# Issue order of scores and values in an attention kernel, with shares of VectorE and GpSimd and the opening loads reordered

**Profiler page.** How to read it: one execution, slowest core, us unless ns; L and a number is a source line. 1 busy time by engine, 2 the same in 40 slices (tenths; PEclk the granted TensorE clock), 3 DMA queues, 4 the chain that set the end, 5 groups by cost and what they waited for, 6 DMA issues and landing times.

```text
span 643.9 us, 10659 instructions
## 1 busy us (share of the span) xinstructions
PE 623.9 (97%) x3203; PEld 548.4 (85%) x3203; DVE 412.0 (64%) x733; ACT 393.8 (61%) x604; POOL 355.1 (55%) x271
## 2 busy tenths in 40 slices
PE   8899999999999999999999999999999999999996
PEld 6688999898999998888888888888878889889885
DVE  5586878687878866443335777336777447777682
ACT  3457686778778778544445665446656462767761
POOL 5555696777879686365555444554445814322321
PEclk9699999999999999999999999999999989999999
DMA  7576677777858642344354444463534746999810
GB/s 190 129 160 162 153 197 172 186 189 157 213 124 227 149 134 75 92 129 130 114 149 146 163 130 163 130 226 123 158 117 137 234 166 214 402 397 401 286 54 26
DMA packets 75291, 111.17 MB, mean 173 GB/s; under 512 B 12017, under 2 KB 38987, under 8 KB 75260
## 3 DMA queue, kind: packets, MB, share of 16 engines
q1 hardware_dynamic: 72738, 106.12, 56.1%
q0 software_dynamic: 1600, 3.10, 1.3%
q10 hardware_dynamic: 922, 1.57, 1.1%
HBM read 76.58 MB, written 13.45 MB: 140 GB/s over the span
## 4 chain that ended last, share of the span: by engine, by line
PE 54%; issue 22%; POOL 14%; DVE 4%; ACT 3%; DMA 1%; POOLq 1%; SPq 0%; ACTq 0%; DVEq 0%
PE value_ps L780 12%; POOL wo_lo L1851 7%; PE bank L1030 6%; PE work_ps L729 5%; PE bank L856 5%; POOL wi_lo L1847 4%; PE score_ps L755 4%; PE score_ps L762 4%; PE bank L1070 3%; PE bank L1041 3%; POOL probs_lo L1803 1%; PE bank L1016 1%; DVE half_max L1413 1%; PE bank L867 1%; PE bank L866 1%
## 5 line engine op out<-in xcount | busy, mean ns | idle before, releaser
L1803 POOL TENSOR_TENSOR probs_lo<-probs,probs_hi 128x772 fp32r<-128x772 f32 x60 | 115.0, 1916 | 58.0 <-ACT probs L1153 57.6
L1413 DVE TENSOR_REDUCE half_max<-work_ps 128x1 f32<-128x384 f32 x180 | 97.7, 554 | 26.5 <-PE work_ps L729 22.3
L1146 ACT ACTIVATE probs_hi<-score_ps 128x768 fp32r<-128x768 f32 x96 | 78.0, 812 | 54.2 <-PE score_ps L762 53.7
L1851 POOL TENSOR_TENSOR wo_lo<-raw_rows,wo_hi 128x512 fp32r<-128x512 f32 x48 | 62.2, 1296 | 83.9 <-ACT wo_hi L1222 83.8
L1515 DVE TENSOR_TENSOR gf<-bank,sig 128x512 f32<-128x512 f32 x48 | 33.2, 691 | 97.9 <-ACT sig L1236 97.7
L1236 ACT ACTIVATE sig<-bank 128x512 f32<-128x512 f32 x48 | 28.7, 598 | 101.3 <-PE bank L856 101.3
L1847 POOL TENSOR_TENSOR wi_lo<-raw_rows,wi_hi 128x512 fp32r<-128x512 f32 x48 | 69.7, 1454 | 34.6 <-ACT wi_hi L1174 32.5
L780 PE MATMUL value_ps<-probs_hi,v_hi 128*128 128x386 f32 x192 | 66.5, 346 | 6.3 <-ACT den L1163 3.7
L729 PE MATMUL work_ps<-k_mask,q_mask 76*128 76x384 f32 x184 | 66.1, 363 | 1.6 <-DVE half_max L1413 1.2
L780 PE MATMUL value_ps<-probs_hi,v_lo 128*128 128x386 f32 x192 | 66.1, 344 | 0.0
L780 PE MATMUL value_ps<-probs_lo,v_hi 128*128 128x386 f32 x192 | 66.0, 344 | 0.0
(11 more groups left out here) (237 smaller groups left out, 1444.9 us busy)
## 6 DMA issues: line engine op xcount, KB each, us to landing
w_raw<-in_moe_w SPq DMA_DIRECT2D x8, 2048.0 KB, 13.2
raw_rows<-in_moe_w_in SPq DMA_DIRECT2D x48, 256.0 KB, 2.8
raw_rows<-in_moe_w_out SPq DMA_DIRECT2D x48, 256.0 KB, 2.7
w_raw<-in_moe_w SPq DMA_DIRECT2D x16, 512.0 KB, 3.6
w_more<-in_moe_w SPq DMA_DIRECT2D x4, 2048.0 KB, 13.7
q_hh<-hi_rows SPq DMA_DIRECT2D x30, 192.0 KB, 3.2
expert_rows<-pad_rows SPq DMA_DIRECT2D x19, 257.0 KB, 5.9
raw_q<-in_q SPq DMA_DIRECT2D x8, 384.0 KB, 3.2
```

The costliest lines, as they stand in the source:

```text
L1146: act.activation(probs_hi[s % RING][:, :, 0:HALF], score_ps[s % 2][:, :, 0:HALF], ACT.Exp, scale=float(D) ** -0.5)
L1413: dve.tensor_reduce(half_max[a][:, x, h:h + 1], ps, AX.X, ALU.max).then_inc(work_free, 1)
L1803: pool.tensor_tensor(probs_lo[s % RING][:], full[:], probs_hi[s % RING][:].bitcast(F32), ALU.subtract).then_inc(probs_pool, 1)
L1851: pool.tensor_tensor(wo_lo[:, s, :], raw_out[:, s, :], wo_hi[:, s, :].bitcast(F32), ALU.subtract).then_inc(wo_ready, 1)
```

**Timings so far.**

| what | before |
|---|---|
| time, median of 3 runs (lowest to highest) | 644.15 us (640.8 to 645.86) |
| profiled execution: its own time / its span | 646.16 us / 643.9 us |
| TensorE matmul busy | 623.9 us, 97% |
| VectorE busy | 412.0 us, 64% |
| ScalarE busy | 393.8 us, 61% |
| GpSimd busy | 355.1 us, 55% |
| chain that ended last, share by engine | PE 54%, issue 22%, POOL 14%, DVE 4%, ACT 3% |

**Task.**

```python
B, H, S, D = 2, 8, 768, 64                       # proj: 64 x 6, float32 throughout
q_bits = (einsum('bhsd,dk->bhsk', q, proj) > 0)  # 6 bits: a bucket for each row; k the same
mask = q_bucket[:, :, :, None] == k_bucket[:, :, None, :]
scores = where(mask, (1 / sqrt(D)) * q @ k.T, -1e9)
scores = scores - max(scores, -1)
attn = exp(scores) / (sum(exp(scores), -1) + 1e-09)
attn_out = attn @ v
x = dense(attn_out)                              # 1536 x 512, hidden 2048, silu
out = x + gated_expert(x)                        # 8 experts, hidden 1024
```

**Modification.** The list `SCORES_OF` names the score tiles that each step issues ahead of its values: step 0 issues two, step s issues s+1, step 11 none. The values stay at a lag of two steps, the rings and the score banks keep their number. In the middle pairs VectorE's low parts go from steps 1, 2, 3, 4 to 0, 2, 4, 6, in the last pair from 1, 3, 5, 7, 8, 9, 10, 11 to 0, 2, 4, 5, 6, 8, 10, 11. Places of the interleaved work move; GpSimd's splits of q and k go ahead of its low part in a step. The next q and k are loaded earlier in a pair; at the program's beginning, the order of copies and loads changes, and the masks of k of pair 0 come from the split parts.

```diff
-          (0, 5, 8), (1, 4, 7), (1, 4, 7)]
-LEFT_PLACES = [(1, 4, 7), (0, 6)]
+          (0, 5, 8), (1, 4, 7), (0, 2, 4)]
+LEFT_PLACES = [(2, 6, 10), (0, 6)]
...
-LOW_ON_DVE = (4, 5, 8, 9), (1, 2, 3, 4), (1, 3, 5, 7, 8, 9, 10, 11)
+LOW_ON_DVE = (4, 5, 8, 9), (0, 2, 4, 6), (0, 2, 4, 5, 6, 8, 10, 11)
+SCORES_OF = [[0, 1]] + [[s + 1] for s in range(1, STEPS - 1)] + [[]]
...
+                if after_hp is not None:
+                    load_qk(pair_heads(after_hp, u))
                 spread_parts(p + 1, 1 - u, 1)
                 lay_shift(p + 1, 1 - u, 0)
-                if after_hp is not None:
-                    load_qk(pair_heads(after_hp, u))
...
             load_qk(0, first_in)
-            sp.wait_ge(first_in[1], 16)
-            load_v(0)
             sp.wait_ge(hi_ready, NX)
             for dst, below, j in ((q_hh[0][0], 0, 0), (q_hh[0][0], 1, 0), (k_hl[0][0], 0, 1)):
                 part_to(sp, dst, below, hi_rows, j, 0, score_in[0])
+            sp.wait_ge(lo_ready, 2)
+            part_to(sp, k_hl[0][0], 1, lo_rows, 1, 0, score_in[0])
             sp.wait_ge(lo_ready, NX)
             part_to(sp, q_lm[0][0], 0, lo_rows, 0, 0, score_in[0])
-            part_to(sp, k_hl[0][0], 1, lo_rows, 1, 0, score_in[0])
+            load_v(0)
...
             load_qk(pair_heads(0, 1))
+            parts_to(sp, 0, 1)
...
-                if kind == "J" and isinstance(p, int) and p == 0:
+                if kind == "J" and isinstance(p, int) and p == 0 and x == "q":
...
-                    pe.wait_ge(lo_ready, NX * p + _X.index((x, h)) + 1)
+                    if isinstance(p, int) and p == 0:
+
+                        pe.wait_ge(proj_ready, 1)
+                        pe.wait_ge(lo_ready, h + 1)
+                    else:
+                        pe.wait_ge(lo_ready, NX * p + _X.index((x, h)) + 1)
...
-                    for _ in scores(p, u, s, kind):
-                        place += 1
-                        prepare(place)
+                    for of in SCORES_OF[s]:
+                        for _ in scores(p, u, of, kind):
+                            place += 1
+                            prepare(place)
...
-            fill_values(0)
-            for x, raw in (("q", raw_q), ("k", raw_k)):
+            for x, raw in (("k", raw_k), ("q", raw_q)):
...
+            fill_values(0)
             fill_values(1)
...
+                    if not last and s in LOW_AT[kind]:
+                        split_low(p + 1, "qk"[LOW_AT[kind].index(s)])
                     if s in LOW_ON_POOL[kind]:
                         low_exponentials(p, s, kind)
-                    if not last and s in LOW_AT[kind]:
-                        split_low(p + 1, "qk"[LOW_AT[kind].index(s)])
```

More of the change, by code:

```diff
@@ L708, in prep @@
                 cols = slice(h * HALF, (h + 1) * HALF)
-                if kind == "J" and isinstance(p, int) and p == 0:
+                if kind == "J" and isinstance(p, int) and p == 0 and x == "q":
                     if h == 0:
-                        pe.wait_ge(first_in["qk".index(x)], 16)
-                    raw = raw_q if x == "q" else raw_k
-                    last = pe.matmul(bank[:, 0:HALF], proj_f[:, "qk".index(x), :], raw[:, cols], start=True, stop=True)
+                        pe.wait_ge(first_in[0], 16)
+                    last = pe.matmul(bank[:, 0:HALF], proj_f[:, 0, :], raw_q[:, cols], start=True, stop=True)
                 elif kind == "J":
@@ L791, in pair @@
                         todo = FIRST_TODO[s]
-                        places = [10 * i // len(todo) if s else 4 + 2 * i for i in range(len(todo))]
+                        products = 4 * len(SCORES_OF[s]) + 6
+                        places = [products * i // len(todo) if s else 4 + 2 * i for i in range(len(todo))]
                     else:
@@ L1196, in _ @@
             act.dma_start(ident, const[:, C_ID:C_ID + P]).then_inc(const_in, 16)
+            for x in "qk":
+                act.wait_ge(first_in["qk".index(x)], 16)
+                split_high(0, x)
             for x, raw, own in (("q", raw_q, q_mask[0]), ("k", raw_k, k_mask[0][0])):
-                act.wait_ge(first_in["qk".index(x)], 16)
                 for h in (0, 1):
@@ L1201, in _ @@
                     act.copy(own[0:D, cols], raw[0:D, cols]).then_inc(own_features, 1)
[L1202 to L1205, removed]
             act.wait_ge(work_free, at(0, "J", 0, "k", 1) + 1)
@@ L1209, in _ @@
             query_masks_to(act, 0, first=True)
+            act.wait_ge(hi_ready, NX)
+            features_to(act, 0, 1)
             split_values(0, 0)
-            act.wait_ge(lo_ready, NX)
-            parts_to(act, 0, 1, range(3, 5))
             pair(0, 0, None, kind=FIRST)
```

**Outcome.** The kernel now needs 9.2% more time.

| what | before | after |
|---|---|---|
| time, median of 4 runs each (lowest to highest) | 644.56 us (640.8 to 645.86) | 702.22 us (701.81 to 703.46) |
| ratio after / before, 95% interval | | 1.0916 (1.0877 to 1.0955) |
| span of the profiled execution | 643.9 us | 700.3 us |

The account below looks back on a forecast made before the run. TensorE was taken to bound the attention. Added waits of 27 us in six middle pairs, about 6 in the last and 3 in the first, less 2 for earlier loads, gave 644 + 34 = 678 us, range 655 to 700.

Parts of the forecast that it names:

- the main mechanism: Attention: scores of step s+2 issue in step s+1, while exponentials of s still wait for the values of s-3.
- the sum: Whole kernel: 27 us for six middle pairs, about 6 last pair, about 3 first, 2 given back: 644 + 34 = 678 us.
- The waits, one by one: Middle pair: TensorE waits of 1.1 us after step 0, 2.4 after 2, 1.2 after 4, 1.3 after 6.
- The longest chain: Middle pair, step 2: denominators, split of k, both exponentials and low part end 4.2 us after the previous step's values.
- Their sum: Middle pair: with 1 us around steps 2 and 8, 7 us of waits against 2 before, so 5 us more.
- Why a step needs 2.8 us where VectorE has the low part: Middle pairs: exponentials 1.5 us, handing over some 0.3, about 1.8 us; with VectorE's 0.96 us low part, 2.8 us between step starts.
- the ring of three buffers: Attention: exponentials of s wait for the values of s-3, after the change the end of step s-1.
- VectorE's list: Middle pairs: VectorE's reductions stand ahead of its low part in its list; no separate size given.
- The step that failed: Middle pairs: 5 us more waiting a pair, counted as 4.5, or 27 us for six.
- Pair 0 and the opening: First pair adds about 3 us; earlier loads at the beginning give back 2.
- The last pair: Last pair, with short steps and eight low parts on VectorE: adds about 6 us.
- The range: Whole kernel: 655 to 700 us around 678, with chance 0.86 of being slower by over 1%.

**Why the prediction was wrong.**

Forecast were 678 us, within 655 to 700; 702.22 us were measured. The direction was right and so was the main mechanism. What failed is the price: the sum held little but waits. The half clock that TensorE ran at behind them, and two copies that came late in the opening, were not in it.

- **The main cause, and right.** The change issues the scores of a step one step earlier against the values. TensorE then wants a score bank (one of the two that it writes scores into) back a step earlier than ScalarE's exponentials and VectorE's low part (its subtraction, which reads that bank) can free it. With this lead undone alone the kernel took 659.5 us instead of 702.2, and TensorE's idle time in the six middle pairs fell from 36.3 to 9.6 us; the other edits are left with some 16 us over the kernel before. With the lead kept and VectorE's old steps put back it still took 693.6 us.
- **The waits, one by one: about right.** Forecast were waits of 1.1, 2.4, 1.2 and 1.3 us after steps 0, 2, 4 and 6 of a middle pair; the trace has 0.64, 2.25, 1.07 and 0.99 us as TensorE's idle time. The longest chain (denominators, ScalarE's two copies that split the next k, two exponentials, low part) was put at 4.2 us and took 4.26.
- **Their sum: right in part by luck.** Forecast were 7 us of waits a pair against 2 before, so 5 us more. Measured were 6.04 us of idle time against 1.00, so 5.05 more. Both terms were 1 us too large: the pair that was read had 1.2 us of idle time before, not 2.
- **Why a step needs 2.8 us where VectorE has the low part: wrong reason.** The prediction derived it from the ring of three buffers, which holds exponentials back until the values of three steps before are done. With a fourth buffer for the high parts the exponentials of step 4 ended 2 us earlier, but the low part did not start earlier, and the middle pairs took 225.5 us against 225.4. After steps 0, 4 and 6 VectorE's list ends last, which the prediction had named only in passing: the low part stands behind the reductions and masks of its step, and after step 4 it began 0.03 us after the last of them, 1.5 us after its exponentials. The Trainium skill, "TensorE: Matmul & The Clock Gate", section "Architectural detail: the array is 16× 32×32, not 1× 128×128", says that VectorE's queue is strict first in, first out. This trace agrees: with the low part put first in the list (and four buffers) those waits left, and TensorE waited 1.9 us for reductions instead. After step 2 it is ScalarE's list, as forecast: with the split of k moved behind these exponentials the wait fell by 0.82 us.
- **The step that failed: 5 us a pair, counted as 4.5, so 27 us for six.** Measured: 47.84 us, 7.97 us a pair. The idle time explains 5.05 us of it. The other 2.9 us are busy time, which the sum put at nothing. The larger part is the clock: behind each wait of 2.25 to 2.35 us it was at about half (0.53 in a window of 3.5 us), some 1.6 us a pair or 10 us in six. One pair shows it by itself: in the kernel with two copies of the opening put earlier, the first middle pair had the same waits without the fall, and took 35.85 us with 29.9 us of busy time, against 37.44 and 31.5. The remaining 1.3 us a pair is there with the clock up too (29.9 us against 28.6 before). The records of matmuls that follow a wait are longer (0.62 us for a pair of scores against 0.52); no run took it apart.
- **Pair 0 and the opening: +1 us forecast, +7.5 measured.** Pair 0 was put at +3 us, and the earlier loads were expected to give back 2. The scores of step 0 did start 3 us earlier (15.59 against 18.57 us), but the second head's copies into the mask buffers were issued at 12.4 us instead of 7.2, beside the loads of the next pair, and TensorE waited 5.7 us for them; 3.1 us of waits for VectorE's low parts came later in the pair. Behind the wait the clock was at 0.50 for 11.7 us; before, too, it had been at 0.51 from 20.0 to 30.4 us. With these copies alone put earlier the kernel took 693.6 us, pair 0 ended 8.2 us earlier, and the clock in it did not fall.
- **The last pair: +6 us forecast, +3.0 measured**, too much. The layers behind gave back 1.9 us that were not forecast. In them the clock was at 0.50 for 6.8 us before (525.1 to 531.9) and for 3.4 us after (584.1 to 587.5), which makes up 1.7 of the 1.9 us.
- **The range** ended at 700 us. What carried the time past it is the busy time in the middle pairs, 17.6 us in all, of which the sum had nothing, and the opening, 6.5 us more than forecast.

**What to carry to other kernels.**

Issuing a consumer's input earlier helps only if the buffer that it overwrites comes free earlier too: follow the buffer's last reader back through that engine's whole list, with the work that stands ahead of it in the same step. A wait that is forecast on TensorE should be priced twice, as idle time and as the half clock that can follow it. When a load or copy moves in an opening, look at what it is now queued beside, and at the clock behind the wait.

**What the hardware showed that was not expected.**

- The clock fell to half behind single waits of 2.25 to 2.35 us, in all six middle pairs of the changed kernel, and not in the wait, but 1.3 to 1.5 us after TensorE had started again (1.00 until 147.00 us, the wait ended at 145.84). The length of the wait alone does not decide it. With four buffers for the high parts the fall came within 0.3 us of the end of the same waits. With the opening's two copies put earlier it came about 0.5 us behind five of these waits and not at all behind the first. With the split of k moved, it came as one wait of 1.43 us ended and 1.4 us behind one of 1.63 us, while the other five waits of 1.43 to 1.52 us had none.
- VectorE's normalisation, which reads two tensors from SBUF, comes twice a pair. The first took 1.63 us in the middle pairs of the changed kernel and 0.61 us before. In the changed kernel it starts while GpSimd's low part is running; one middle pair, VectorE and then GpSimd:

```profile
130.19 1.63 DVE L1462 SCALAR_TENSOR_TENSOR xf<-un,rden 128x384 f32<-128x384 f32 x1
```

```profile
129.54 1.86 POOL L1809 TENSOR_TENSOR probs_lo<-probs,probs_hi 128x772 fp32r<-128x772 f32 x1
```

  It ended at 131.82 us, 0.42 us after GpSimd's. The reductions behind it came late, and TensorE's wait of 0.72 us for them, until 132.34, followed. The Trainium skill, "GPSIMD Engine Reference", section "1. Specifications", says that GpSimd's SBUF interfaces are shared with VectorE and that VectorE instructions with two SBUF inputs contend for them. The trace agrees, at 1.0 us a pair; no run tested it apart. Before, the normalisation started just ahead of GpSimd's low part and kept its time, and GpSimd's two low parts took 4.35 us instead of about 3.7:

```profile
109.03 0.61 DVE L1456 SCALAR_TENSOR_TENSOR xf<-un,rden 128x384 f32<-128x384 f32 x1
109.14 4.35 POOL L1803 TENSOR_TENSOR probs_lo<-probs,probs_hi 128x772 fp32r<-128x772 f32 x2 [0.57 <-ACT probs L1153]
```
